# Attention by decayed state woven with a gated network: TensorE's lone units in a loop, three pieces a woven unit, roots for three tiles at once, the state's decay on VectorE

### What is the reference?

```python
# attention: B, H, S, D = 4, 8, 768, 48
for t in range(S):
    cur = einsum('bhd,bhe->bhde', u * k[t], v[t])
    y[t] = einsum('bhd,bhde->bhe', r[t], state + cur)
    state = w * state + einsum('bhd,bhe->bhde', k[t], v[t])
x = y as (B, S, H * D)
# first network, per batch: d_model 384, d_ff 1024
h = relu(x @ w_in); u, v = h[:, :512], h[:, 512:]
v_n = (v - mean(v)) / sqrt(var(v) + 1e-6)
x2 = (u * (w_spatial @ v_n + b_spatial)) @ w_out
# second network: d_ff 1024
h = relu(x2 @ w_in2); c = convolution of h along the sequence with 3 taps
out = (h * sigmoid(c)) @ w_out2
```

### What does the change do?

The seventh unit no longer stands by itself: the woven units of a batch are the six of the next one, and the last batch of the first network has only the end of the last unit beside it. TensorE's six lone units become a loop of three turns; the loop over batches is written out on all engines. A woven unit has three pieces, the window of the unit before standing with the update. The second half of a batch's `x_in` is loaded, split and subtracted inside that batch, and a u tile stands among the v tiles. Roots are taken for three tiles at once. The decay of the state (`fade`) is one multiplication by a table on VectorE in place of four scaled copies on ScalarE. The first loads have another order, and the bias and taps have a semaphore of their own.

```diff
 
-        return b * NC + NC + 1 + i, (NC + 1 + i) % 2
-
-    WOVEN_UNITS = (NC, NC, NC - 1, 0)
+        return b * NC + NC + i, b * (NC // 2) + NC // 2 + i // 2, i % 2
...
         for j in range(KX):
             sp.sem_inc(x2_stored[j], START)
         sp.dma_start(wu[:, :, :], wu_d).then_inc(wu_in, 16)
+        load_kr(0, 0)
         sp.dma_start(ident, ident_d).then_inc(const_in, 16)
+        load_kv(0, 0)
         sp.dma_start(mask[:, :], mask_d).then_inc(const_in, 16)
-        for k in range(2):
-            load_kr(k, k)
-            load_kv(k, k)
+        load_kr(1, 1)
+        load_kv(1, 1)
         load_w1(0)
-        sp.dma_start(bsp[:, :], bsp_d.to_broadcast([128, S])).then_inc(const_in, 16)
-        sp.dma_start(convw[:, :, :], conv_d).then_inc(const_in, 16)
+        sp.dma_start(bsp[:, :], bsp_d.to_broadcast([128, S])).then_inc(bias_in, 16)
+        sp.dma_start(convw[:, :, :], conv_d).then_inc(bias_in, 16)
...
+                n, _, k = unit_of(b, i)
+                if begun(b, i):
+                    return
+                store_y(n - 1, 1 - k)
+                if i == 0:
+                    load_x(b, 1)
+                if not final(b) and has_next(b, i):
                     load_kv(n + 1, 1 - k)
-                store_y(n - 1, 1 - k)
...
-        with sp.Fori(0, B - 2) as b:
-            batch(b, NC, True)
-        batch(B - 2, NC - 1, False)
-        sp.wait_ge(faded_late, UNITS)
+        for b in range(B):
+            batch(b)
         for i in range(LOADS2):
...
+        def fade(n, k, x, ready, done):
+
+            dve.wait_ge(ready, n + 1)
+            dve.tensor_tensor(faded[:, x, :], state[:, k, x, 0:HP * D],
+                              wfade[:, :, :].rearrange("p h d -> p (h d)"), ALU.mult).then_inc(done, 1)
...
@@ -412,13 +434,15 @@
 
         for n in range(NC):
             k, following = n % 2, ((n + 1) // 2, (n + 1) % 2)
+            fade(n, k, 0, start_ready, faded_early)
             for g in PLACED[:3]:
                 place(n, k, g, ALONE)
             carry_to_middle(n, k, ALONE)
             prepare_coarse(n + 1, *following)
+            fade(n, k, 1, middle_ready, faded_late)
+            place(n, k, 2, ALONE)
             carry_on(n, k, n, ALONE)
-            for g in PLACED[3:]:
-                place(n, k, g, ALONE)
+            place(n, k, 1, ALONE)
             prepare_pairs(n + 1, *following)
             scale_r(n + 1, *following)
...
+        def inverse_root(b, g):
+
+            n = 2 * b + g + 1
+            ve, sd, rs, scratch = (mv_of(g, c) for c in range(1, 5))
+            dve.wait_ge(sd_ready, n)
+            dve.reciprocal(rs, sd).then_inc(inverse, 1)
+            dve.wait_ge(inverse, n)
+            dve.tensor_tensor(scratch, rs, ve, ALU.mult).then_inc(product_ready, 1)
+            dve.wait_ge(product_ready, n)
+            dve.tensor_tensor(scratch, scratch, rs, ALU.mult).then_inc(squared, 1)
+            dve.wait_ge(squared, n)
+            dve.tensor_scalar(scratch, scratch, -0.5, 1.5, ALU.mult, ALU.add).then_inc(factor, 1)
+            dve.wait_ge(factor, n)
+            dve.tensor_tensor(rs, rs, scratch, ALU.mult).then_inc(refined, 1)
+
+        def normalise(b, i):
+
+            dve.wait_ge(refined, 2 * b + i // 3 + 1)
+            vi = v[:, i % VS, :]
+            dve.tensor_scalar(vi, vi, mv[:, i, 0:1], mv[:, i, 3:4], ALU.subtract, ALU.mult).then_inc(v_norm, 1)
...
+        def batch(b):
+            carry_unit(b, 0)
+            statistics(b, 0)
+            statistics(b, 1)
+            place_coarse(b, 0)
+            statistics(b, 2)
+            variance(b, 0)
+            low_x(b, 1)
+            place_pairs(b, 0)
+            inverse_root(b, 0)
+            for i in range(3):
+                normalise(b, i)
+            prepare(b, 0, COARSE[:2])
+            statistics(b, 3)
+            carry_unit(b, 1)
+            prepare(b, 0, COARSE[2:])
+            statistics(b, 4)
+            statistics(b, 5)
+            variance(b, 1)
+            place_coarse(b, 1)
+            inverse_root(b, 1)
+            for i in range(3, NC):
+                normalise(b, i)
+            place_pairs(b, 1)
+            prepare(b, 1)
             gate(b, 0)
-            place_pairs(b, 1, units)
-            prepare(b, 1, units, COARSE)
-            carry_unit(b, 2, units)
+            carry_unit(b, 2)
...
+        def batch(b):
+            own(b, 0)
+            relu_v(b, 0)
+            relu_v(b, 1)
+            ahead(b, 0)
+            relu_v(b, 2)
+            root(b, 0)
+            split_x(b, 1)
             relu_u(b, 0)
-            v_step(b, 6)
+            relu_v(b, 3)
+            high_vn(b, 0)
+            high_vn(b, 1)
+            own(b, 1)
+            high_vn(b, 2)
+            relu_v(b, 4)
+            relu_v(b, 5)
+            root(b, 1)
+            ahead(b, 1)
             relu_u(b, 1)
-            v_step(b, 7)
-            ahead(b, 1, units)
...
+            n, _, k = unit_of(b, i)
+            if not begun(b, i):
+                pe.wait_ge(carried, START + n)
+                pe.wait_ge(placed, len(PLACED) * (n + 1))
+                from_window(1 - k, (0,), WOVEN).then_inc(half_done, 1)
+            if not final(b):
+                update(n, k, home_of(b, i))
+            if not begun(b, i):
+                pe.wait_ge(half_done, START + n - NC)
                 from_window(1 - k, (1,), WOVEN).then_inc(y_done, 1)
-            if i < units:
-                update(n, k, WOVEN)
-
-        def second_of(n, k):
+
+        def second(b, i):
+            n, _, k = unit_of(b, i)
             pe.wait_ge(start_ready, n + 2)
-            coarse(n)
+            if not begun(b, i):
+                coarse(n)
             from_state(n, k, WOVEN)
 
...
         def v_tile(b, i):
 
@@ -1067,18 +1061,18 @@
             elif i < 5:
...
             if j == 0:
-                pe.wait_ge(v_relu, b * NC + NC)
+                pe.wait_ge(v_relu, b * NC + 1)
             else:
                 pe.wait_ge(u_relu, START + b * NJ + j)
+            pe.wait_ge(xT_low, 2 * KX * b + KX * (h + 1))
...
-        def batch(b, units):
-            first(b, 0, units)
+        def batch(b):
+            first(b, 0)
             v_tile(b, 0)
             v_tile(b, 1)
-            second(b, 0, units)
+            second(b, 0)
             v_tile(b, 2)
+            u_tile(b, 0)
+            third(b, 0)
             v_tile(b, 3)
-            third(b, 0, units)
+            first(b, 1)
             v_tile(b, 4)
-            fourth(b, 0, units)
             v_tile(b, 5)
-            first(b, 1, units)
+            second(b, 1)
+            u_tile(b, 1)
+            s_part(b, 0, 0)
+            third(b, 1)
+            s_part(b, 0, 1)
+            u_tile(b, 2)
+            first(b, 2)
+            s_part(b, 1, 0)
+            s_part(b, 1, 1)
+            second(b, 2)
+            out_tile(b, 0)
+            u_tile(b, 3)
+            third(b, 2)
+            s_part(b, 2, 0)
+            s_part(b, 2, 1)
+            first(b, 3)
+            out_tile(b, 1)
...
-        update(NC, NC % 2, WOVEN)
-        second_of(NC, NC % 2)
-        pairs(NC, NC % 2, WOVEN)
-        fourth_of(NC, NC % 2)
-        pe.wait_ge(w1_low, PIECES1)
-        with pe.Fori(0, B - 2) as b:
-            batch(b, NC)
-        batch(B - 2, NC - 1)
-        batch(B - 1, 0)
+        with pe.Fori(0, NC // 2) as p:
+            for k in range(2):
+                unit(p * 2 + k, k)
+        pe.wait_ge(w1_low, 2)
+        for b in range(B - 1):
+            batch(b)
+        last_one(B - 1)
...
```

More of the change, by code:

```diff
@@ L176, in x2_part @@
     def x2_part(b, a, h, j):
-        if isinstance(b, int) and b == B - 1:
+        if b == B - 1:
             return xk[:, a, j, h * HS:(h + 1) * HS]
@@ L277, in third @@
                     load_kr(n + 2, k)
-            for i in range(3):
+            first(0)
+            if final(b):
+                return
+            third(0)
+            for i in range(1, 4):
                 first(i)
                 third(i)
+            first(4)
             load_x(b + 1, 0)
-            first(3)
-            third(3)
-            first(4)
             store_x2(b, 0)
@@ L500, in place_coarse, with next_of @@
+        def next_of(b, i):
+            return unit_of(b, i + 1)
+        def place_coarse(b, i):
+            if not final(b):
+                n, _, k = unit_of(b, i)
                 for g in PLACED[:3]:
                     place(n, k, g, WOVEN)
[L502 to L508, removed]
+                if has_next(b, i):
+                    scale_r(*next_of(b, i))
@@ L509, in place_pairs @@
+        def place_pairs(b, i):
+            if not final(b):
+                n, _, k = unit_of(b, i)
                 for g in PLACED[3:]:
                     place(n, k, g, WOVEN)
[L511 to L520, removed]
@@ L522, in pair_of @@
[L522 to L539 removed]
+                if has_next(b, i):
+                    prepare_pairs(*next_of(b, i))
@@ new lines, in prepare @@
```

(291 more changed lines are left out.)

258 lines of the change are left out of this document (98 added, 160 removed).

### What does the profiler show before the change?

The page is one execution under the profiler, slowest core; times in us unless marked ns, Lnnn a source line. Parts: engine busy times, 40 slices in busy tenths (PEclk is TensorE's granted clock), DMA queues, the critical chain, the costliest instruction groups (busy, mean ns, idle before and its releaser), DMA issues. The chain is left out here.

```text
span 741.3 us, 22617 instructions
## 1 busy us (share of the span) xinstructions
PE 658.4 (89%) x9476; PEld 616.7 (83%) x9476; DVE 469.7 (63%) x834; ACT 305.8 (41%) x763; POOL 240.7 (32%) x198
## 2 busy tenths in 40 slices
PE   1677778899998699989879999899899999999997
PEld 1677666689986599879668898789899999999997
DVE  2587957556665845467854554822288777777774
ACT  1244343322343322233432223423475655655654
POOL 1444522322221323131232111235533433433333
PEclk9755559899999879899969999999999999999999
DMA  6065621123423213142312321600040510600101
GB/s 222 28 195 138 198 88 38 36 65 115 147 72 100 59 46 101 49 132 70 124 36 61 93 77 43 235 0 1 3 126 0 155 38 1 192 1 0 65 1 65
DMA packets 35011, 59.64 MB, mean 80 GB/s; under 512 B 2912, under 2 KB 27616, under 8 KB 34912
## 3 DMA queue, kind: packets, MB, share of 16 engines
q1 hardware_dynamic: 30208, 51.11, 22.4%
q0 software_dynamic: 4704, 7.08, 3.8%
HBM read 41.66 MB, written 16.52 MB: 78 GB/s over the span
## 5 line engine op out<-in xcount | busy, mean ns | idle before, releaser
L65 PE MATMUL psum<-w,vn 128*128 128x384 f32 x576 | 116.7, 352 | 3.6 <-POOL vn L630 1.5
L1404 POOL TENSOR_TENSOR gated<-work,gated 128x383 fp32r<-128x383 f32 x64 | 77.2, 1227 | 117.7 <-ACT gated L1323 117.7
L65 PEld LDWEIGHTS psum<-w,vn 128*128 128x128 f32 x576 | 103.7, 196 | 7.1 <-POOL vn L630 2.2
L65 PE MATMUL acc<-w,gated 128*128 128x384 f32 x576 | 106.1, 338 | 0.4 <-POOL gated L1404 0.4
L935 PEld LDWEIGHTS psum<-lev 48*64 48x64 f32 x3840 | 77.7, 162 | 34.2 <-issue 33.9
L935 PE MATMUL psum<-lev 48*64 48x32 f32 x3840 | 83.8, 243 | 22.5 <-issue 8.8
L381 DVE COPY_PREDICATED blocks<-mask,psum 128x256 f32<-128x256 int32 x96 | 48.9, 510 | 84.9 <-ACT blocks L696 55.0
L65 PEld LDWEIGHTS acc<-w,gated 128*128 128x128 f32 x576 | 101.3, 188 | 0.8 <-POOL gated L1404 0.8
L332 DVE TENSOR_TENSOR lev<-kr,wlev 112x512 f32<-112x512 f32 x120 | 97.2, 864 | 0.0
L636 POOL TENSOR_TENSOR gated<-work,gated 128x384 fp32r<-128x384 f32 x32 | 34.4, 1076 | 169.3 <-ACT gated L696 169.3
L65 PE MATMUL psum<-xT,w 128*128 128x384 f32 x288 | 62.0, 362 | 14.2 <-ACT hidden L797 12.4
(11 more groups left out here) (81 smaller groups left out, 995.2 us busy)
## 6 DMA issues: line engine op xcount, KB each, us to landing
kr<-in_kr SPq DMA_DIRECT2D x24, 448.0 KB, 3.8
kv<-in_kv SPq DMA_DIRECT2D x24, 416.0 KB, 3.7
w_raw<-in_w SPq DMA_DIRECT2D x10, 768.0 KB, 7.2
first_out<-x2s SPq DMA_DIRECT2D x18, 384.0 KB, 3.3
attention_out<-y SPq DMA_DIRECT2D x48, 96.0 KB, 2.1
x_in<-attention_out SPq DMA_DIRECT2D x8, 576.0 KB, 4.7
x_other<-first_out POOLq DMA_DIRECT2D x4, 1152.0 KB, 7.5
out_dram<-out SPq DMA_DIRECT2D x24, 192.0 KB, 2.0
```

The costliest lines, as they stand in the source:

```text
L65: last = pe.matmul(out, left(a, k), right(c, k), start=(first and k == ks[0] and n == 0), stop=(final and k == ks[-1] and n == 2))
L1404: pool.tensor_tensor(gated[:, g % 2, 1, lo:hi], work[:, g % 2, lo:hi], gated[:, g % 2, 0, lo:hi].bitcast(fp32), ALU.subtract).then_inc(g_l ...
```

### How fast was the old version?

| | us |
|---|---|
| median of 3 runs (lowest to highest) | 743.68 (741.76 to 746.4) |
| the profiled execution, its span | 743.14, 741.3 |
| TensorE, VectorE, ScalarE, GpSimd busy | 658.4, 469.7, 305.8, 240.7 |
| mean granted clock of TensorE (1 is full) | 0.915 |
| six lone units on TensorE, by its timeline | 22.2 to 90.2 |
| the seventh unit, by the same | 94.2 to 107.4 |
| first v tile of the last batch of the first network | 462.4 |

### What did the forecast say?

It took the taps' load to bound TensorE's start, VectorE the lone units and batch heads, and a full TensorE the stretch behind a head. Savings 4 + 6.5 + 6 - 2, about 15 us, gave 729, 8 in 10 between 714 and 743.

### Did it help?

The edit saved 3.6% of the run time.

| | us | ratio to the kernel before (95% interval) |
|---|---|---|
| before, median of 4 runs (lowest to highest) | 742.72 (740.99 to 746.4) | |
| after, median of 4 runs | 716.48 (715.95 to 716.63) | 0.9639 (0.96 to 0.9678) |

The change takes 26.2 us. The profiled execution of the kernel after has a span of 714.1 us and a mean granted clock of 0.935 (before: 741.3 and 0.915). TensorE runs the same 9,476 products in 641.6 us of busy time, 16.8 less than before, and waits 10.4 us less. VectorE is busy 481.0 us (+11.3), ScalarE 258.8 (-47.0).

A forecast was written before the change was run, and what follows sets the result against it.

The forecast's parts named there:

- the writing out of the loop over batches: Batches written out in place of a loop: taken as costing nothing.
- The start: TensorE's first wait no longer includes bias, taps, the second unit's loads and a weight piece: 4 us of 15.59 saved.
- The seventh unit: Its stretch before the v tiles goes: they start 12 us earlier, its pieces cost about 6 later; net 6 to 7.
- Roots and carries: Woven batch heads: two chains of small VectorE operations replace six, no carry waits for ScalarE; about 6 us saved in all.
- Fades in the lone units: Two fades a unit on VectorE, 0.32 us each, about 4 us over six lone units, half paid back: +2.
- The way to a slower end: Batch heads wait about 12 us for x's second half; 5 us more TensorE idling in each of four gives about 752.

### Why was the prediction right or wrong?

The direction and the range (714 to 743 us) held; the likeliest time, 729, was 12.5 us too high. The main cause of the gain is VectorE's work in the heads of the batches (the stretch of the v tiles), cut by taking roots for three tiles at once: with the roots taken apart again, and all else kept, the kernel took 730.81 us against 716.48, 14.3 us more (15.7 by the ratios), about half of the 26.2. In the trace of that run 2.5 us of the difference lie ahead of the first root, so the roots' own share is some 12 to 14. Joined in the kernel before, as the only change, they gave 6 us by the ratio and 10 by the medians (732.33 against 741.97), so part of their worth needs the new order, in which three tiles are normalised in one go. The order of the first loads is the second: put back, 723.33 us, 6.9 more. The decay on VectorE is worth 2.8 us by the medians (719.28), which the intervals do not separate. Undone together with the loop of the lone units they leave 741.8 us, ratio 1.0012 (0.997 to 1.0054) to the kernel before. The three single steps add up to 24.0 of the 25.3 us between 741.8 and 716.48, but what a part is worth depends on the others, as the roots show. The loop was not tried by itself, nor was the writing out of the loop over batches, which the forecast took as nothing.

- **The start, forecast 4 us.** Mechanism right, size too small: TensorE begins at 7.88 us in place of 15.59 (at 9.35 and 10.09 in two other traces with the same loads). I took VectorE's tables and ScalarE's copies for the next limit; they were not, the last wait is that for the mask's load.
- **The seventh unit, forecast 6 to 7 us net (12 earlier, 6 given back).** By itself this step gave less. With loads, decay, roots and the loop of the lone units undone, so that the restructuring stands alone, the kernel is not faster by the ratio, and 3.6 us faster by the medians. In the trace of its longest run, 7.3 us above its median, the first v tile comes 8.7 us earlier, not 12, since it waits 4.50 us for x; the three batches, with the unit's work in them, are 6.8 us longer, near the 6 of the forecast. So 2 us are left, and then the rest is 7.9 us longer, by two waits of TensorE in the last batch: one behind its own half of x (4.56 us against 1.06), which the forecast named only as the way to a slower end, and one behind the normalisation of three tiles with their roots one by one (5.19 against 1.50), which it did not have. With the roots joined the step is worth more: between the kernel before with joined roots (732.33 us) and the kernel after, 5 to 6 us are left for restructuring and loop when loads and decay are taken off. That is an estimate by difference, and near the forecast.
- **Roots and carries, forecast 2 us for each of three heads.** Mechanism right, the term mis-sized: taking the roots apart costs 12 to 14 us. Its chains alone make it 3 us a head (2.54 us in place of 1.01, twice in each), and the last batch, which has no woven units, has a head too (with the roots apart its stage took 285.05 us against 281.70). That no carry waits for ScalarE, the other half of the term, is the decay's 2.8 us, not separated.

VectorE's time on the tile of means, variances and roots fell by more than the joining, from 49.48 us to 25.63: it is 35.15 with the roots apart in the new order. In the kernel before some operations of the chains were far longer than their usual 0.16 us, mostly those with two operands in SBUF, where GpSimd worked at the same moment. VectorE before:

```profile
120.25 1.01 DVE L455 SCALAR_TENSOR_TENSOR mv<-mv 128x1 f32<-128x1 f32 x1
...
138.40 1.21 DVE L465 TENSOR_TENSOR mv<-mv 128x1 f32<-128x1 f32 x1
```

GpSimd at the same moments, two answers:

```profile
119.96 1.28 POOL L630 TENSOR_TENSOR vn<-v,vn 128x512 fp32r<-128x512 f32 x1 [8.74 <-ACT vn L696]
```
```profile
138.32 1.28 POOL L630 TENSOR_TENSOR vn<-v,vn 128x512 fp32r<-128x512 f32 x1 [3.45 <-ACT vn L696]
```

Both pairs end together (121.26 and 121.24, 139.61 and 139.60): the small operation ends when GpSimd's does. The Trainium skill, page "SBUF — State Buffer", section "SBUF: two separate sides", says of the port pair that the two engines share: "The shared pair is an exclusive lock, not a bandwidth split", and counts a VectorE operation with two SBUF operands among its users, against a GpSimd operation that reads SBUF, as these do; the trace agrees. In the new order the products of the chains run before the low parts of their tiles, not between them, and none is long: 0.165 to 0.169 us joined, 0.158 to 0.163 apart. So these long operations have no part in the 14.3 us. No run shows that they cost anything at the end: with all four parts undone they are gone as well (35.13 us on that tile), and that kernel is no faster by the ratio.

- **Fades in the lone units, forecast +2 us (0.32 us each, 4 in all, half paid back).** In the lone units the size held: that stretch is 2.5 us shorter with the decay on ScalarE. (It grew by 4.4, but 3.64 of it are the seventh unit's coarse levels, which now stand there.) The price of a fade did not hold: it takes 0.34 to 0.36 us by itself, but eleven of them take 11.28 us of VectorE there, because three run beside GpSimd operations and take 3.59, 3.60 and 1.29. (In the kernel before it was a scaling of `lev`, 0.68 us by itself, that took up to 3.91.) One of them and the GpSimd operation beside it, in the kernel after:

```profile
34.97 3.59 DVE L406 TENSOR_TENSOR faded<-state,wfade 112x192 f32<-112x192 f32 x1
```
```profile
34.46 3.89 POOL L637 TENSOR_TENSOR w<-w_raw,w 128x1536 fp32r<-128x1536 f32 x1
```

With the decay on ScalarE, the wait for x behind the lone units is 4.74 us in place of 2.55, and in the end the term has the other sign, within the spread.
- **The way to a slower end, x inside each batch.** The wait is there, 1.5 to 2.6 us of TensorE behind VectorE's part of x in each of the three woven batches, and in the last one 2.8 behind ScalarE's copy of a u tile, which stands behind its part of x. That is about half of the 5 that I priced for each of four heads, or less; TensorE's other waits in the woven batches shrank by more (in all it is idle 28.1 us there against 33.0 before).

The forecast worked in waits. In the traces 16.8 of the 27.2 us come as shorter busy time of the same products, at a mean granted clock of 0.935 in place of 0.915: some stretches behind a wait in a head run at the lower level, 1.2 GHz (nine products of a u tile in 3.25 us), and at 2.4 GHz they take 1.83. How much of the end the clock gives by itself stays open: useless products ahead of two waits of the kernel before kept the level up in the trace, with a median of 736.1 against 745.43 us, but a ratio of 0.9987 (0.9935 to 1.004).

### What carries over to other kernels?

In a stretch that a busy VectorE holds in order, count its small dependent operations, not their elements: three roots in one chain took what one did, and joining them gave 12 to 14 us of 730. Look at the longest of a group, not only its mean, and at what GpSimd does at that moment: a fade priced at 0.32 us took 3.59. But a long operation is not yet a long kernel; here no run shows what these cost at the end. And a stage that is taken out is not gained before its work has a place: the 8.7 us that the first v tile came earlier were given back behind as long as the roots were taken one by one.

### What did the runs show of the hardware?

- A VectorE operation on one column with two operands in SBUF takes about 0.16 to 0.19 us, and up to 1.23 where a GpSimd operation of 1.29 us runs; one of 192 columns takes 0.35 us, and 3.59 beside a GpSimd operation of 3.89.
- Nine products of 128 rows and 384 columns take 1.85 us behind a wait of 1.97 us that follows useless products (the 2.4 GHz level), and 3.25 behind a wait of 4.54 us with none (the 1.2 GHz level).
